# All four pairs' block sums of the first batch element in one TensorE call, and a new first-phase order

### What does this kernel compute?

```python
k_sum = k.reshape(B, H, nb, 32, D).max(axis=3)      # block maxima of the keys
v_sum = v.reshape(B, H, nb, 32, D).mean(axis=3)     # block means of the values
scores_l = where(|i - j| < 16, scale * q @ k.T, -1e9)
scores_s = scale * q @ k_sum.T + log(32)
a = softmax(concat([scores_l, scores_s]))
x = a @ concat([v, v_sum])                          # (B, 768, 512)
# channel mix
xk = mu_k * x + (1 - mu_k) * x_prev;  xr = mu_r * x + (1 - mu_r) * x_prev
x = sigmoid(xr @ w_r) * (relu(xk @ w_k) ** 2 @ w_v)
# mixer
u = x + (relu(x.T @ w_tok1) @ w_tok2).T
out = u + relu(u @ w_ch1) @ w_ch2
```

### What does the change do?

One `block_sums` call for pairs 0 to 3 takes the place of two calls with two pairs each in the first batch element. It stands behind the first two `turn_p` calls; one call stood ahead of them. The semaphore counts of its readers follow. The loads of the values `Vnat` of pairs 2 and 3 stand directly behind those of pairs 0 and 1. `attend(0)` and `attend(1)` both stand ahead of `scores(3)`, and `v_product(0, 1)` comes later. The lists of the other engines are reordered for the first phase. The number of multiplications, loads and vector operations is the same. Below, the GpSimd, ScalarE and VectorE lists are cut to their first parts.

```diff
             def load_vnat(b, p):
                 if b > 0:
-                    sp.wait_ge(vsummed, 2)
+                    sp.wait_ge(vsummed, 1)
...
             load_k(sp, 0)
             load_k(sp, 1)
+            load_q(sp, 2)
             load_k(sp, 2)
-            load_q(sp, 2)
             load_vnat(0, 0)
             load_vnat(0, 1)
-            load_v(0)
-            load_k(sp, 3)
-            load_q(sp, 3)
-            load_v(1)
             load_vnat(0, 2)
             load_vnat(0, 3)
+            load_k(sp, 3)
+            load_v(0)
+            load_v(1)
+            load_k(sp, 4)
+            load_q(sp, 3)
             load_group(4)
+            load_v(2)
             load_q(sp, 4)
-            load_k(sp, 4)
-            load_v(2)
             load_k(sp, 5)
-            load_q(sp, 5)
             load_v(3)
             load_group(0)
...
 # GpSimd
             norm_head(1, 0)
+            norm_head(1, 1)
             window_keys(3)
-            norm_head(1, 1)
             window_means(3)
+            norm_head(2, 0)
+            window_keys(4)
+            norm_head(2, 1)
             difference(0)
-            norm_head(2, 0)
-            norm_head(2, 1)
...
             group_low(0, 0)
+            group_low(0, 1)
+            norm_head(4, 0)
+            norm_head(4, 1)
+            group_low(0, 2)
+            group_low(0, 3)
             mix_low(0, 1, 2)
             mix_low(0, 1, 3)
-            norm_head(4, 0)
-            norm_head(4, 1)
-            group_low(0, 1)
-            group_low(0, 2)
-            group_low(0, 3)
...
 # ScalarE
             def spread_means(p):
-                act.wait_ge(vsummed, p // 2 + 1)
+                act.wait_ge(vsummed, 1)
...
             def first_means(i):
-                act.wait_ge(vsummed, i + 1)
+                act.wait_ge(vsummed, 1)
...
             def means():
-                act.wait_ge(vsummed, 3)
+                act.wait_ge(vsummed, 2)
...
             negate(2)
-            spread_means(0)
             turned_out(0)
             exps(2, 0)
             exps(2, 1)
-            keep(0)
+            spread_means(0)
             turned_out(1)
             spread_means(1)
+            first_means(0)
+            keep(0)
             keep(1)
+            turned_out(2)
             negate(3)
-            first_means(0)
             exps(3, 0)
             exps(3, 1)
...
 # VectorE
             turned_out(1)
+            first_mix(0)
             maxima(3)
-            first_mix(0)
             first_xr(0)
             first_mix(1)
+            turned_out(2)
             first_xr(1)
             sums(3)
             invert(3)
-            turned_out(2)
...
             k_square(0, 0)
+            sums(5)
             k_low(0, 0)
-            sums(5)
+            invert(5)
             k_square(0, 1)
+            add_mask(6)
             group_high(2)
-            invert(5)
-            mix(1, 0, 0)
-            add_mask(6)
...
 # TensorE
             scores(2)
-            block_sums(0, (0, 1))
             turn_p(0, 0)
             turn_p(0, 1)
+            block_sums(0, range(CB))
             turn_p(1, 0)
+            turn_p(1, 1)
             attend(0)
-            turn_p(1, 1)
+            attend(1)
             scores(3)
-            attend(1)
-            block_sums(0, (2, 3))
             turn_p(2, 0)
             turn_p(2, 1)
             first_r(0)
...
             k_product(0, 2)
+            turn_p(5, 0)
             v_product(0, 0)
-            turn_p(5, 0)
-            v_product(0, 1)
+            k_product(0, 3)
             turn_p(5, 1)
-            k_product(0, 3)
             scores(7)
             attend(5)
             k_product(0, 4)
             block_sums(1, range(CB))
+            v_product(0, 1)
             k_product(0, 5)
```

More of the change, by code:

```diff
@@ L315, in _ @@
             load_k(sp, 1)
+            load_q(sp, 2)
             load_k(sp, 2)
-            load_q(sp, 2)
             load_vnat(0, 0)
             load_vnat(0, 1)
-            load_v(0)
-            load_k(sp, 3)
-            load_q(sp, 3)
-            load_v(1)
             load_vnat(0, 2)
             load_vnat(0, 3)
+            load_k(sp, 3)
[3 more added lines that the diff above has]
+            load_q(sp, 3)
             load_group(4)
+            load_v(2)
             load_q(sp, 4)
-            load_k(sp, 4)
-            load_v(2)
             load_k(sp, 5)
-            load_q(sp, 5)
             load_v(3)
             load_group(0)
+            load_vnat(1, 0)
+            load_k(sp, 6)
             load_group(1)
-            load_k(sp, 6)
-            load_q(sp, 6)
             load_means(sp, 4)
-            load_k(sp, 7)
+            load_means(sp, 5)
+            load_q(sp, 5)
             load_v(4)
             load_v(5)
+            load_k(sp, 7)
+            load_means(sp, 6)
             load_group(2)
-            load_means(sp, 5)
+            load_k(sp, 8)
+            load_means(sp, 7)
+            load_q(sp, 6)
+            load_vnat(1, 1)
             load_v(6)
-            load_means(sp, 6)
-            load_vnat(1, 0)
+            load_vnat(1, 2)
+            load_vnat(1, 3)
+            load_k(sp, 9)
+            load_q(sp, 7)
             load_group(3)
-            load_vnat(1, 1)
-            load_k(sp, 8)
-            load_q(sp, 7)
             load_q(sp, 8)
-            load_vnat(1, 2)
-            load_means(sp, 7)
+            load_v(7)
             load_q(sp, 9)
-            load_k(sp, 9)
-            load_vnat(1, 3)
+            load_v(8)
+            load_q(sp, 10)
+            load_means(sp, 8)
             load_k(sp, 10)
[L357 to L360, removed]
             write_blocks(8)
@@ L538, in _ @@
             norm_head(1, 0)
+            norm_head(1, 1)
             window_keys(3)
-            norm_head(1, 1)
             window_means(3)
+            norm_head(2, 0)
+            window_keys(4)
+            norm_head(2, 1)
             difference(0)
-            norm_head(2, 0)
-            norm_head(2, 1)
             difference(1)
+            window_means(4)
             mix_low(0, 1, 0)
-            window_keys(4)
             norm_head(3, 0)
             norm_head(3, 1)
-            window_means(4)
             window_keys(5)
@@ L569, in _ @@
             window_keys(7)
+            group_low(2, 0)
             norm_head(5, 1)
-            group_low(2, 0)
+            group_low(2, 1)
             window_means(7)
-            group_low(2, 1)
+            window_keys(8)
             group_low(2, 2)
             group_low(2, 3)
+            window_means(8)
+            window_keys(9)
             group_low(1, 2)
+            norm_head(6, 0)
+            mix_low(1, 0, 0)
             group_low(1, 3)
-            window_keys(8)
-            window_means(8)
+            norm_head(6, 1)
             group_low(3, 0)
-            mix_low(1, 0, 0)
-            norm_head(6, 0)
-            norm_head(6, 1)
+            mix_low(1, 0, 1)
             group_low(3, 1)
-            window_keys(9)
-            mix_low(1, 0, 1)
             norm_head(7, 0)
@@ L789, in _ @@
             spread_means(2)
-            turned_out(2)
             mix_high(0, 1, 1)
+            first_means(1)
+            spread_means(3)
             keep(2)
             turned_out(3)
-            spread_means(3)
-            mix_high(0, 1, 2)
             keep(3)
@@ L798, in _ @@
             exps(4, 0)
-            first_means(1)
             exps(4, 1)
-            mix_high(0, 1, 3)
             gate_r(0, 0)
+            mix_high(0, 1, 2)
             gate_r(0, 1)
@@ L805, in _ @@
             turned_out(4)
+            mix_high(0, 1, 3)
             negate(5)
-            keep(4)
             exps(5, 0)
@@ L812, in _ @@
             k_first(0, 1)
+            keep(4)
+            k_first(0, 2)
             k_high(0, 1)
-            mix_chunk(1, 0, 0)
             negate(6)
+            exps(6, 0)
             turned_out(5)
-            mix_high(1, 0, 0)
-            exps(6, 0)
             exps(6, 1)
-            k_first(0, 2)
             k_high(0, 2)
             k_first(0, 3)
+            mix_chunk(1, 0, 0)
             keep(5)
+            k_high(0, 3)
             negate(7)
+            k_first(0, 4)
+            mix_chunk(1, 0, 1)
+            mix_high(1, 0, 0)
+            mix_high(1, 0, 1)
+            k_high(0, 4)
+            means()
             exps(7, 0)
-            k_high(0, 3)
             exps(7, 1)
[L828 to L831, removed]
+            turned_out(6)
             k_first(0, 5)
-            turned_out(6)
-            mix_high(1, 0, 1)
             keep(6)
@@ L1221, in _ @@
             k_square(0, 0)
+            sums(5)
             k_low(0, 0)
-            sums(5)
+            invert(5)
             k_square(0, 1)
+            add_mask(6)
             group_high(2)
-            invert(5)
-            mix(1, 0, 0)
-            add_mask(6)
+            maxima(6)
             k_low(0, 1)
-            maxima(6)
+            k_square(0, 2)
```

(12 more changed lines are left out.)

### Where does the old version spend its time?

One profiled execution on the slowest core, in us unless ns is written; L12 is line 12 of the kernel. 1 busy time (PEld: TensorE's weight loads), 2 busy tenths in 40 slices (PEclk: granted clock), 3 DMA queues, 4 the chain that ended last, 5 costly groups with the idle time before them and its releaser, 6 DMA issues.

```text
span 464.4 us, 7575 instructions
## 1 busy us (share of the span) xinstructions
PE 457.0 (98%) x2950; PEld 394.3 (85%) x2950; DVE 216.1 (47%) x353; ACT 144.2 (31%) x349; POOL 145.2 (31%) x160
## 2 busy tenths in 40 slices
PE   8999999999999999999999999999999999999996
PEld 6757888788878888888888889898989899899985
DVE  6775768845764535744388325232222322231112
ACT  2764446544455434532121221011110111111010
POOL 4689997822345014642466203000000000000000
PEclk9799999999999999999999999999999999999999
DMA  8969820555324424213242112021102111020002
GB/s 295 330 218 295 279 84 16 162 161 148 109 60 118 126 69 160 85 37 104 71 114 65 25 26 69 0 78 26 25 10 68 18 27 24 3 69 0 1 0 68
DMA packets 49394, 42.27 MB, mean 91 GB/s; under 512 B 23312, under 2 KB 38352, under 8 KB 49360
## 3 DMA queue, kind: packets, MB, share of 16 engines
q1 hardware_dynamic: 48928, 41.40, 31.0%
q10 hardware_dynamic: 432, 0.40, 0.3%
HBM read 32.25 MB, written 6.29 MB: 83 GB/s over the span
## 4 chain that ended last, share of the span: by engine, by line
PE 92%; POOL 3%; DVE 3%; issue 1%; ACT 1%; DVEq 0%; POOLq 0%
PE psum L1420 28%; PE psum L1422 28%; PE psum L1421 28%; PE psum L1459 2%; PE psum L1506 2%; PE psum L1625 1%; POOL Pr L498 1%; POOL xkr L527 1%; DVE Wa L1091 1%; PE psum L1480 1%; POOL Wa L517 1%; PE psum L1520 1%; PE psum L1466 0%; DVE X L1412 0%; POOL Xr L509 0%
## 5 line engine op out<-in xcount | busy, mean ns | idle before, releaser
L1420 PE MATMUL psum<-xkr,Wa 128*128 128x384 f32 x320 | 108.9, 340 | 0.0
L1422 PE MATMUL psum<-xkr,Wa 128*128 128x384 f32 x320 | 107.8, 337 | 0.0
L1421 PE MATMUL psum<-xkr,Wa 128*128 128x384 f32 x320 | 107.5, 336 | 0.0
L1406 DVE SCALAR_TENSOR_TENSOR hid<-psum,hid 128x384 fp32r<-128x384 f32 x48 | 26.7, 557 | 120.9 <-ACT hid L993 120.9
L993 ACT ACTIVATE hid<-psum 128x384 fp32r<-128x384 f32 x48 | 23.6, 492 | 178.9 <-PE psum L1422 178.9
L1420 PE MATMUL psum<-Wa,hid 128*128 128x512 f32 x192 | 77.2, 402 | 0.0
L1422 PE MATMUL psum<-Wa,hid 128*128 128x512 f32 x192 | 76.0, 396 | 0.0
L1421 PE MATMUL psum<-Wa,hid 128*128 128x512 f32 x192 | 75.5, 393 | 0.0
L1420 PEld LDWEIGHTS psum<-xkr,Wa 128*128 128x128 f32 x320 | 60.1, 188 | 3.7 <-issue 0.5
L1421 PEld LDWEIGHTS psum<-xkr,Wa 128*128 128x128 f32 x320 | 60.2, 188 | 2.8
L1422 PEld LDWEIGHTS psum<-xkr,Wa 128*128 128x128 f32 x320 | 60.0, 188 | 0.0
(11 more groups left out here) (116 smaller groups left out, 631.6 us busy)
## 6 DMA issues: line engine op xcount, KB each, us to landing
RawA<-in_w SPq DMA_DIRECT2D x5, 1024.0 KB, 9.8
RawA<-in_w SPq DMA_DIRECT2D x20, 256.0 KB, 2.7
VW<-in_vwin SPq DMA_DIRECT2D x16, 288.0 KB, 5.4
KT<-in_k SPq DMA_DIRECT2D x8, 400.0 KB, 5.6
Vnat<-in_vnat SPq DMA_DIRECT2D x8, 384.0 KB, 8.1
turned<-pblk SPq DMA_DIRECT2D x32, 96.0 KB, 1.9
PTs<-turned SPq DMA_DIRECT2D x8, 384.0 KB, 3.7
out_x<-X SPq DMA_DIRECT2D x12, 256.0 KB, 2.9
```

Of the source, the lines that this page charges most:

```text
L1406: dve.scalar_tensor_tensor(hid[:, slot, 1, :], bank[n % 2][:, 0:TT], 0.0, hid[:, slot, 0, :].bitcast(F32), ALU.max, ALU.subtract).then_inc ...
L1420: pe.matmul(dst, left[0], right[0], start=start, stop=False)
L1421: pe.matmul(dst, left[0], right[1], start=False, stop=False)
L1422: return pe.matmul(dst, left[1], right[0], start=False, stop=stop)
```

### How long did it take before?

| | before |
|---|---|
| median of the timed runs | 464.52 us |
| the profiled execution's own time | 466.26 us |
| its span | 464.4 us |
| TensorE busy | 457.0 us (98%) |
| weight loads of TensorE | 394.3 us (85%) |
| VectorE / ScalarE / GpSimd busy | 216.1 / 144.2 / 145.2 us |
| share of TensorE in the chain that ended last | 92% |
| bandwidth in the first five slices of 11.6 us | 295, 330, 218, 295, 279 GB/s |
| granted TensorE clock, the first three slices | 9, 7, 9 tenths |

### What was predicted before the run?

TensorE was taken to bound the kernel nearly everywhere. Saving -1.9, pause +0.9, later attend and scores +0.5 and reorder -0.3 summed to -0.8 us, hence 463.7 us, range 462.2 to 465.5 us.

### What happened to the run time?

Run time stayed within half a per cent, up by 0.3%.

The changed kernel took 466.62 us (465.64 to 467.81, 14 runs), against 464.94 us (463.34 to 467.43, 14 runs) of the kernel before: a ratio of 1.003, with an interval of 1.0017 to 1.0044. It is slower by about 0.3%, some 1.4 to 1.7 us. The two profiled executions hide it: 466.22 us now and 466.26 us before, both with a span of 464.4 us. The profile of before is one of that kernel's slower executions, so differences have to be read inside the first 30 us and not from the ends. The executions also reach the attention at slightly different times (the scores of step 1 start at 7.85 us before and at 7.44 us after), so distances between rows say more than the times of rows.

A forecast was written before the change was run, and what follows sets the result against it.

The forecast's parts named there:

- TensorE bounds the kernel nearly everywhere, so less work means less time.: Whole kernel: TensorE busy 457.0 of 464.4 us; only its work, idle time and clock in the first 20 us matter.
- The saving.: Block sums, first batch element: one merged call replaces two calls of 4.27 us together, saving 1.2 to 2.7 us.
- The pause ahead of the first transposition.: TensorE from 12.71 us: idles about 0.8 us for the first normalisation, perhaps 0.2 us more between the heads.
- The later first attend and scores.: First attend and scores of step 3: later means make them wait for ScalarE's copies, another 0.3 to 0.8 us.
- The values "ask for no more bytes, only earlier ones, and should have landed by about 14 us".: Loads of the values of pairs 2 and 3: no more bytes, landed by about 14 us, no cost in the sum.
- The reorder of the other engines: Other engines' lists: should keep GpSimd ahead and may remove TensorE's idle 0.33 us at 62.82 us; -0.3 us.
- The strongest way to the other side: Pause at 12.7 us prolongs half clock; step 3's chain shifts 1.5 us, about 465.6 us; slower by over 0.2%: 0.22.

The follow-up runs named there:

- the first group of experiments: Four kernels: changed kernel with new pause filled, 468.04 us; kernel before with old wait filled, 465.08; changed kernel with merge undone, 467.49; kernel before with merge alone, 468.61.

### Why was the prediction wrong?

The prediction was 463.7 us, 0.8 us faster than the 464.5 us it started from. Measured was 466.6 us, against 464.9 us of the kernel before on the same occasions.

**Main cause.** Waits of TensorE take the place of the products that the merge removes, and the order around the merged call puts off the scores of step 3. At full clock the first transposition starts 1.61 us after the scores of step 2 in both kernels: the kernel before puts its first call of 1.50 us into that time, the changed one waits. The second call, 1.50 us, is gone too, and 2.16 us of waiting for the first dense operand stand in its stretch. The scores of step 3 start 7.73 us after those of step 2 end, against 5.61 us before: 2.1 us later. The means now come out of the merged call, behind two transpositions, and ScalarE copies them behind the exponentials of step 2, so the first attend starts 1.44 us later; both attends stand ahead of the scores, another 0.68 us. The kernel with all of the change but the merge, two calls again on the new loads, lists and order of attends, took 467.5 us, 3.3 us above the 464.2 us of the kernel before on the same chip (2.4 to 5.3 us), and its first attend is as late. With the merge 1.7 us are left.

From the scores of step 3 to the long run of first dense products are 10.65 us in the kernel before, 10.20 us in the changed one, 10.62 and 10.95 us in the two with the clock held, and 10.55 to 11.22 us in six of the other seven. With the loads alone moved it is 12.05 us (29.92 - 17.87); there the clock was at half from 18.3 to 21.7 us, inside the distance. In the kernel before that distance is TensorE's own work, without a wait; in the changed one 1.5 us of that work is missing and the distance is no shorter at full clock. So a delay of the scores is carried along, and the removed products aren't gained.

**TensorE bounds the kernel nearly everywhere, so less work means less time.** This is the step that failed. It holds behind 38 us, where no wait of TensorE is over 0.4 us. In the first 20 us even the kernel before, with its clock held, waits 0.18, 0.21 and 0.72 us for GpSimd ahead of three transpositions, and 0.62 us for VectorE at 34.20 us. What sets the pace in the first phase is a chain through ScalarE, VectorE, GpSimd and the loads. A busy share of 98% over the whole span hid that.

**The saving.** It was put at 1.2 to 2.7 us, and at 1.9 us in the sum. The two calls took 4.27 us, the merged one 2.79 us at half clock: 1.48 us of TensorE work, in the range. At full clock it took 1.52 us, as predicted from the call of the second batch element. That the merged call is cheaper was right; that the end would move by it was not. The Trainium skill, "TensorE: Matmul & The Clock Gate", Part 3, says that small products placed on different tiles of the array run at the same time; the traces agree, with 48 products on four tiles in 1.52 us against 24 on two in 1.50 us.

**The pause ahead of the first transposition.** It was put at 0.8 us, with perhaps 0.2 us between the heads; it measured 1.61 us. With the clock held the kernel before has 0.18 us of waiting in the same place, so 1.43 us of pause stand where the first call stood: what that call saved there, the pause took. The estimate took its 12.71 us from an execution in which the scores of step 2 had run at half clock (1.48 us for a row that takes 0.85 us at full clock), so that the normalisation seemed closer behind them.

**The later first attend and scores.** These were put at 0.3 to 0.8 us, as a wait for ScalarE's copies. They measured 2.1 us at full clock: 1.44 us for the first attend, 0.68 us for having both attends ahead of the scores. ScalarE's copy was indeed what came last: it copies the means from 15.42 to 16.22 us, right behind 1.62 us of exponentials, and the first attend starts at 16.32 us. Of the 1.44 us, 0.66 us had gathered by the first transposition of step 1 (4.28 against 3.62 us after the scores of step 2), which stands behind the merged call. The mechanism was right, its size wrong by 1.6 us against the 0.5 us of the sum. This term was the largest miss.

**The values "ask for no more bytes, only earlier ones, and should have landed by about 14 us".** They did land by then: the last was issued at 4.5 us and took at most 8.9 us. What was left out is what stands behind them in the same queue. With the two value loads alone moved up, and everything else as before, the kernel took 465.9 us against 464.2 us (465.1 against 464.0 us in executions at full clock), since the keys of step 3 came late: GpSimd waited 1.60 us for them, and a transposition 1.62 us for the normalisation that stood behind. The new lists and the new order of loads take that wait away: in the changed kernel GpSimd doesn't wait for these keys.

**The reorder of the other engines** was counted as 0.3 us for the idle time at 62.8 us. That idle time did go. But its main worth is to repair the merge: on the old lists and order of attends, with the merge and its two loads, the kernel took 468.6 us, with the whole change 466.6 us.

**The strongest way to the other side** named a longer stretch at half clock. The stretch came: the clock fell in the pause at about 12.1 us and was back at 19 us. But with throwaway products in both early waits of the changed kernel, and the clock at 0.998 or more in seven of nine executions, it still took 466.1 us, 0.37% above the kernel before, where without them it was 0.3% above. The kernel before with throwaway products in its one early wait took 465.1 us, 0.07% above itself without them, and the changed kernel stays 1.0 us above that. So the clock isn't the main cause of the loss; its share is nothing by the ratios and 0.7 us by the distances of the medians (1.7 without, 1.0 us with throwaway products). It counts more in the merge on the old lists, which went from 468.6 to 466.4 us when its clock was held. The Trainium skill, the same page, "What's actually happening", says that "the default state is throttled, and activity releases the throttle"; these runs agree as far as they go: the granted clock fell to half in or just behind a wait of TensorE, came back to full while TensorE was busy without a break (13 to 19 us in the changed kernel), and stayed full in most executions with the waits filled.

**A rival that gave no gain.** The wait of 1.41 us (2.16 us with the clock held) ahead of the first dense products looked like the cost of the removed second call, which used to cover it. With the operand made earlier, that wait went and the time didn't (467.0 against 466.1 us): a transposition waited 1.45 us for GpSimd instead, and the dense products started only 0.42 us earlier. The wait moved to the next engine in the chain. That rules out a gain of 2 us from moving these calls, not that the operand matters at all.

What stays open is the exact share of the loads and of the attend order within the 3.3 us. Alone and on the old lists they cost 1.7 and 5.7 us, 7.4 us in sum, and together on the new lists 3.3 us, so the parts don't add up. No run has ScalarE's old order in the changed kernel, so its share isn't shown either; the merged call ends at 15.14 us with the clock held and ScalarE is free at 15.40 us, so its order by itself can hold back the first means by 0.3 us at most.

### What carries over to other kernels?

Before TensorE work is priced, ask in that stretch which chain brings the next step's first product, and count from the end of one step's scores to the start of the next; in the stretch of 20 us here, removing 1.5 us of products bought less than the 3.3 us that the order around it cost. Products that stand in a wait save nothing when they go, if the wait is for something else. Moving a load up in a full queue moves down all that was ahead of it: price the transfers that are pushed back, not the one that is brought forward. And a wait in front of an engine is not the price of what used to fill it until taking the wait away moves the end. The releaser that a profile names for a wait is to be compared with when each of the things waited for was ready.

### What did the runs show of the hardware?

A wait of 0.80 us of TensorE for the key maximum was followed by a fall to half clock in some executions and not in others: in the profiled execution of the kernel before the clock fell at about 9.6 us, 0.25 us after that wait, and in the profile with the loads alone moved, whose TensorE list is the same, it stayed full behind it. In the 18 executions of the kernel before beside the first group of experiments, eleven had a mean clock of 1.0 and took 463.6 to 465.1 us, and the other seven had 0.992 to 0.996 and took 464.3 to 466.5 us. The changed kernel, with its wait of 1.61 us, never had more than 0.995 in 14 executions. One profile of a kernel can therefore be off its usual time by what the clock did in the first 20 us; that of before, at 466.3 us, is 1.3 to 2 us above the medians of 464.2 to 464.9 us.

Throwaway products hold the clock but aren't free: 12 of them in a wait that they did not lengthen took the kernel before from 464.0 us at full clock to 465.1 us.
